# Sparse attention, routed experts and a gated output on one core: GpSimd's tile sums and stores at other places, gathers of 96 rows, a shorter rounding in routing, and the last output products in another order

## The chip, the cores and the metric

One core of a Trainium2 chip. The time is that of one execution on the device, in microseconds (us), and of several runs the median is taken. TensorE (PE), VectorE (DVE), ScalarE (ACT), GpSimd (POOL) and SyncE (SP, which here only issues transfers) each run their own stream of instructions and wait for one another through semaphores.

## What is computed

```python
# 4 batches x 8 heads, 576 tokens, head_dim 64; then 2304 tokens of 512
scores = q @ k.T / 8
scores = where(scores >= max(scores) - tau, scores, -1e9)
attn = exp(scores - max) / (sum + 1e-9)
x = (attn @ v) as rows of 512, one a token
# 8 experts, one for each token
logits = x @ w_gate; e = argmax(logits); gate = max of softmax(logits)
x = gate * (relu(x @ w1[e]) @ w2[e])
# gated output
out = ((x @ w_a) * (x @ w_b)) @ w_out      # d_ff 1536
```

## The kernel before

All products are exact to about float32: each operand is split into a high part (rounded by ACT, `..._hi`) and a low part (the rest, subtracted by DVE or POOL, `..._lo`), and PE runs three matmuls for one product (`three`, L1017 to L1019; L1153 to L1155 for the output products).

**Attention and routing (to about 322 us).** Attention writes the tokens' rows to DRAM (`token_rows`) and leaves the expert logits in SBUF. `routing` then works out for each token its place in the order of the experts: `pos` (L807), `hi`, the block of 128 places in which it lies, and `lo`, the place in the block. From `hi` come `high_hot` (L817) and POOL's `digits` (L835), from `lo` the one-hot `lane_hot` (L821); PE turns them into the list of tokens in order (L758), which is `places` in SBUF, and once more by rows for DRAM (L1164).

**Experts (to about 603 us).** The ordered tokens are worked in windows of one expert each, 270 or 342 wide; here there are nine. For each window POOL gathers up to 342 token rows with three indirect transfers of 128, 128 and 86 rows (`gather_rows`, L1470), all on one semaphore `s_rows`; SP has loaded the window's list of tokens (L1029) before that. PE transposes the rows (`transposes`, L1088): four groups of 128 columns (k = 0 to 3), each of three pieces (r = 0 to 2), into two PSUM banks that are used in turn. ACT and DVE take high and low parts (L1191, L1302), so that group k + 2 can be written only when DVE has read group k. The window's rows are transposed during the window before, only the first window's stand alone. POOL also takes the low parts of half the weights of the next expert (`split_lo`, L1464, four a time), right behind a gather, and DVE those of the other half (L1296). PE runs its windows in a loop over the experts, which jumps back between two experts.

**Gated output (from about 603 us).** Three tiles (n) of 768 tokens times 12 chunks (f) of 128 of d_ff make 36 steps q. In a step PE runs seven products of 2x2-blocked sub-matrices (`product`, 42 matmuls of 384 columns) for chunk q and then `down(q - 1)`, 18 matmuls of 512 columns in six groups s, which adds the chunk before to the six output banks. For this, sums are needed: of the chunk's weights (`chunk_sums(q + 2)`, POOL L1550, L1552, L1555), of the next tile (`tile_sum`, POOL L1539, four a tile) and of the products (ACT L1245, DVE L1347 to L1361, POOL L1584 and L1586). DVE multiplies a by b (L1364), ACT and DVE split the result (L1278, L1368). The low parts of chunk q + 1 are DVE's L1315 in the middle of step q. POOL runs in its written order:

```python
for q in range(STEPS):
    n, f = q // FC, q % FC
    if q + 2 < STEPS:
        chunk_sums(q + 2)
    ...                                    # L1584, L1586
    if n + 1 < MTILES and f in (4, 5, 7, 8):
        tile_sum(n + 1, (4, 5, 7, 8).index(f))
    if n and f == 1:
        store(n - 1)
```

`tile_sum` j = 2 overwrites what unit 3 of the low parts of the tile reads, and waits for it (`s_tile_lo`); DVE takes that unit at the end of step f = 7 (L1308). At a tile's end the six output banks are scaled by ACT (four) and DVE (two) into `out_sb`, which lies over `tile_y`, and POOL stores them with six indirect transfers (`store`, L1564). SP may load the next tile into `tile_y` only when they have landed. At the very end nothing is left but scaling and storing the last tile.

## Time and profile before

| | |
|---|---|
| median of three runs | 1053.5 us (1052.43 to 1053.58) |
| the profiled execution, its own time | 1050.4 us |
| its span | 1048.7 us |
| mean granted TensorE clock | 0.975 |
| busy: PE / DVE / ACT / POOL | 92% / 65% / 49% / 49% of the span |

The profile is one execution. Shares of busy time are means over three stages with different limits, so what matters is each place at which PE stands still, and what ended each of those waits.

### The profile page before, as it was taken

To read this page: it belongs to the slowest core of one execution; us is meant where nothing else is said; L and a number is where in the kernel's file an instruction comes from. 1 tells how busy PE (TensorE), PEld (TensorE's weight loads), DVE (VectorE), ACT (ScalarE), POOL (GpSimd) and SP (SyncE) were. 2 spreads that over 40 slices of the span, in tenths; PEclk is the share of its full clock that TensorE was granted. 3 is DMA by queue.
4 is the path that set the end of the run, shared out by engine and by line. 5 is a ranking of instruction groups with operands and counts; after the bars stand their busy time and mean duration, and the time that the engine had idled before them with its cause. 6 is when DMAs were issued, how large, how long until landed. Compare 5 with 4: busy or idle time off the path is not lost.

```text
span 1048.7 us, 19388 instructions
## 1 busy us (share of the span) xinstructions
PE 966.0 (92%) x6596; PEld 846.2 (81%) x6597; DVE 677.0 (65%) x1230; ACT 515.5 (49%) x900; POOL 513.6 (49%) x376
## 2 busy tenths in 40 slices
PE   4899999999973998999998999999999989999995
PEld 4676667667653998999988889988989989989994
DVE  6888888888845233432344665877767878666652
ACT  5877777778751244444444433433434433433331
POOL 4444444544342705554437645655575655655433
PEclk9999999999995998999999999999999999999998
DMA  4131322333413334445555133122241212221201
GB/s 170 52 116 61 134 79 84 106 103 110 176 53 116 128 109 144 175 165 195 208 204 192 60 117 122 62 71 80 61 179 63 81 57 74 101 81 64 88 1 61
DMA packets 39282, 112.80 MB, mean 108 GB/s; under 512 B 9711, under 2 KB 23812, under 8 KB 35260
## 3 DMA queue, kind: packets, MB, share of 16 engines
q1 hardware_dynamic: 26172, 77.48, 21.4%
q0 software_dynamic: 7872, 28.53, 7.8%
q10 hardware_dynamic: 5184, 6.10, 1.7%
q8 instruction: 29, 0.48, 0.2%
q14 instruction: 25, 0.20, 0.1%
HBM read 97.36 MB, written 14.72 MB: 107 GB/s over the span
## 4 chain that ended last, share of the span: by engine, by line
PE 53%; issue 4%; POOL 4%; DVE 4%; DMA 2%; ACT 1%; ACTq 1%; SPq 0%; POOLq 0%; DVEq 0%
PE bank L1017 13%; PE bank L1018 13%; PE bank L1019 13%; PE bank L1154 5%; PE bank L1153 5%; PE bank L1155 5%; POOL weights_lo L1464 2%; PE bank L1088 1%; DMA weights_raw<-in_w 1%; DVE weights_lo L1296 1%; DMA rows<-token_rows,ordered_token 1%; DVE out_weights_lo L1315 1%; DVE chunk_lo L1315 1%; POOL tile_sums L1539 1%; DMA next_window_tokens<-ordered_tokens 1%
## 5 line engine op out<-in xcount | busy, mean ns | idle before, releaser
L1017 PE MATMUL bank<-tile_hi,chunk_hi 128*128 128x384 f32 x504 | 171.7, 341 | 11.2 <-DVE sum L1355 10.5
L1019 PE MATMUL bank<-tile_hi,chunk_lo 128*128 128x384 f32 x504 | 170.5, 338 | 0.0
L1018 PE MATMUL bank<-tile_lo,chunk_hi 128*128 128x384 f32 x504 | 170.5, 338 | 0.0
L280 POOL TENSOR_TENSOR qk_lo<-raw_qk,qk_hi 128x704 fp32r<-128x704 f32 (+2 forms) x45 | 74.7, 1662 | 138.8 <-ACT qk_hi L512 138.8
L1320 DVE SCALAR_TENSOR_TENSOR h_lo<-bank,h_hi 128x270 fp32r<-128x270 f32 (+1 forms) x72 | 31.7, 452 | 150.3 <-ACT h_hi L1216 150.3
L491 ACT ACTIVATE exp<-scores,negmax_tau 128x576 f32<-128x576 f32 x144 | 103.3, 744 | 47.6 <-DVE negmax_tau L587 46.7
L587 DVE TENSOR_REDUCE negmax_tau<-scores 128x1 f32<-128x576 f32 x144 | 105.1, 755 | 21.8 <-PE scores L341 20.7
L1550 POOL TENSOR_TENSOR chunk_sums<-chunk_raw 128x512 f32<-128x512 f32 x36 | 64.1, 1780 | 91.2 <-DVE chunk_lo L1315 79.3
L1017 PEld LDWEIGHTS bank<-tile_hi,chunk_hi 128*128 128x128 f32 x504 | 94.5, 188 | 15.6 <-DVE sum L1355 12.7
L607 DVE SCALAR_TENSOR_TENSOR probs<-scores,thresh,exp 128x576 f32<-128x576 f32 x128 | 100.0, 814 | 7.1 <-DVE thresh L594 3.1
L1245 ACT COPY product<-bank 128x384 f32<-128x384 f32 x72 | 34.6, 480 | 140.3 <-PE bank L1019 140.3
L1017 PE MATMUL bank<-x_hi,weights_hi 128*128 128x270 f32 (+1 forms) x288 | 88.2, 306 | 9.4 <-issue 5.8
L1018 PEld LDWEIGHTS bank<-tile_lo,chunk_hi 128*128 128x128 f32 x504 | 94.5, 188 | 1.3
L1019 PEld LDWEIGHTS bank<-tile_hi,chunk_lo 128*128 128x128 f32 x504 | 94.6, 188 | 0.0
L1470 POOL DMA_INDIRECT rows<-token_rows,next_window_tokens x27 | 32.1, 1189 | 127.3 <-DMA next_window_tokens<-ordered_tokens 117.0
L1017 PE MATMUL bank<-h_hi,weights_hi 128*128 128x270 f32 (+1 forms) x288 | 88.0, 306 | 3.2 <-DVE h_lo L1320 3.2
L1278 ACT CAST ab_hi<-ab 128x768 fp32r<-128x768 f32 x36 | 30.1, 837 | 117.5 <-DVE ab L1364 117.5
L1018 PE MATMUL bank<-x_lo,weights_hi 128*128 128x270 f32 (+1 forms) x288 | 87.4, 303 | 0.0
L1019 PE MATMUL bank<-x_hi,weights_lo 128*128 128x270 f32 (+1 forms) x288 | 87.3, 303 | 0.0
L1584 POOL TENSOR_TENSOR b_sb<-sum,product 128x384 f32<-128x384 f32 x36 | 46.5, 1290 | 80.5 <-ACT product L1245 80.5
L1019 PE MATMUL bank<-h_hi,weights_lo 128*128 128x270 f32 (+1 forms) x288 | 85.7, 297 | 0.0
L1018 PE MATMUL bank<-h_lo,weights_hi 128*128 128x270 f32 (+1 forms) x288 | 85.6, 297 | 0.0
(201 smaller groups left out, 2538.7 us busy)
## 6 DMA issues: line engine op xcount, KB each, us to landing
chunk_raw<-in_w SPq DMA_DIRECT2D x36, 768.0 KB, 4.3
weights_raw<-in_w SPq DMA_DIRECT2D x8, 2048.0 KB, 8.0
weights_raw<-in_w POOLq DMA_DIRECT2D x8, 2048.0 KB, 7.9
raw_qk<-in_qk SPq DMA_DIRECT2D x15, 1040.0 KB, 5.1
values<-in_vg SPq DMA_DIRECT2D x16, 392.0 KB, 3.2
tile_y<-ordered_yT SPq DMA_DIRECT2D x3, 1536.0 KB, 7.5
token_rows<-work SPq DMA_DIRECT2D x16, 256.0 KB, 2.5
ordered_yT<-y ACTq DMA_DIRECT2D x7, 540.0 KB, 4.3
```

The costliest lines, as they stand in the source:

```text
L280: nc.gpsimd.tensor_tensor(lo[b][:, c0:c1], raw[b][:, c0:c1], hi[b][:, c0:c1].bitcast(F32), ALU.subtract).then_inc(s_split, 1)
L491: nc.scalar.activation(expd[g % 2][:, :], score_cols(g), ACT.Exp, bias=negmax[:, g % SLOT, 0:1]).then_inc(s_exp, 1)
L587: nc.vector.tensor_reduce(negmax[:, g % SLOT, 0:1], score_cols(g), AX.X, ALU.max, negate=True).then_inc(s_neg, 1)
L607: nc.vector.scalar_tensor_tensor(masked(g), score_cols(g), thresh[:, g % SLOT:g % SLOT + 1], expd[g % 2][:, :], ALU.is_ge, ALU.mult, accum ...
L1017: nc.tensor.matmul(out, wh, ah, start=first, stop=False)
L1018: nc.tensor.matmul(out, wh, al, start=False, stop=False)
L1019: return nc.tensor.matmul(out, wl, ah, start=False, stop=last)
L1153: nc.tensor.matmul(o_ps[s][:, :], gh[q % 2][:, cols], wh[:, :], start=(f == 0), stop=False)
L1154: nc.tensor.matmul(o_ps[s][:, :], gh[q % 2][:, cols], wl[:, :], start=False, stop=False)
L1155: last = nc.tensor.matmul(o_ps[s][:, :], gl[q % 2][:, cols], wh[:, :], start=False, stop=(f == FC - 1))
L1550: nc.gpsimd.tensor_tensor(sums[:, 0:2, :, :], b12_b22, b11_b12, ALU.subtract).then_inc(s_w3sum, 1)
L1584: nc.gpsimd.tensor_tensor(b_sb[:, 0:HT], u2[:, :], p5[:, :], ALU.add).then_inc(s_b2, 1)
```

## The change

Six edits. (1) In routing, `hi` and `lo` come from adding and subtracting a large constant, which rounds `pos` to whole blocks, in place of comparing with all 18 block bounds and counting; `hi` is then 128 times the block, and the table that it is compared with (R_HIGH) is multiplied by 128 as well. (2) The third gather of each window reads 96 rows, ten of them unused. (3) The three gathers have a semaphore each, and the first two groups of transposes go piece by piece, both groups of a piece once it has landed. (4) The third and fourth sum of the next tile are issued in steps f = 8 and 9 in place of 7 and 8. (5) A tile's six stores are issued three in step f = 1 and three in f = 2. (6) In the last two steps half of the output groups are held back, and the last two chunks are added bank by bank, bank 0 first; the last chunk's a*b lies in a buffer of its own.

```diff
+GATHER_ROWS = [-(-n // 32) * 32 for n in GROUP_ROWS]
...
+BY_BLOCKS = 1.5 * 2.0 ** 23 * P
...
-                step(nc.vector.tensor_tensor(above[:, :, :], over_columns(pos[:, :]),
-                                             over_blocks(R_FROM, TB).broadcast_to([P, TB, TB]), ALU.is_ge))
-                step(nc.vector.tensor_reduce(hi[:, :], above[:, :, :], AX.X, ALU.add))
-                nc.vector.scalar_tensor_tensor(lo[:, :], hi[:, :], -float(P), pos[:, :],
-                                               ALU.mult, ALU.add).then_inc(s_low, 1)
+                step(nc.vector.tensor_scalar(above[:, :], pos[:, :], -(P - 1) / 2, BY_BLOCKS, ALU.add, ALU.add))
+                step(nc.vector.tensor_scalar(hi[:, :], above[:, :], BY_BLOCKS, None, ALU.subtract))
+                nc.vector.tensor_tensor(lo[:, :], pos[:, :], hi[:, :], ALU.subtract).then_inc(s_low, 1)
...
+        def ab_parts(q):
+
+            if q < STEPS - 1:
+                return gh[q % 2][:, :], gl[q % 2][:, :]
+            return tuple(x[1][:, 0, :, :].rearrange("p k c -> p (k c)") for x in (tile_hi, tile_lo))
...
-                    sp.wait_ge(s_rows, c * (16 * GROUPS))
+                    for landed in s_rows:
+                        sp.wait_ge(landed, c * 16)
...
+                    def turned(k, r):
+                        n = GROUP_ROWS[r]
+                        return nc.tensor.transpose(x_ps[k % 2][:, r * P:r * P + n], rows[0:n, r, k * P:(k + 1) * P],
+                                                   consts[0:n, C_ID:C_ID + n])
+
                     if ks[0] == 0:
-                        pe.wait_ge(s_rows, (c + 1) * (16 * GROUPS))
-                    for k in ks:
-                        if k >= 2:
+                        for r in range(GROUPS):
+                            pe.wait_ge(s_rows[r], (c + 1) * 16)
+                            for k in ks:
+                                last = turned(k, r)
+                                if r == GROUPS - 1:
+                                    last.then_inc(s_xT, 1)
+                    else:
+                        for k in ks:
                             pe.wait_ge(s_xl, c * KD + k - 1)
-                        for r, n in enumerate(GROUP_ROWS):
-                            last = nc.tensor.transpose(x_ps[k % 2][:, r * P:r * P + n], rows[0:n, r, k * P:(k + 1) * P],
-                                                       consts[0:n, C_ID:C_ID + n])
-                        last.then_inc(s_xT, 1)
+                            for r in range(GROUPS):
+                                last = turned(k, r)
+                            last.then_inc(s_xT, 1)
...
-                transposes(0, (0, 1, 2, 3))
+                transposes(0, (0, 1))
+                transposes(0, (2, 3))
...
-                    if q:
-                        down(q - 1)
-                down(STEPS - 1)
+                    if 0 < q < STEPS - 2:
+                        down(q - 1, 0, MS)
+                    elif q == STEPS - 2:
+                        down(q - 1, 0, MS // 2)
+                    elif q == STEPS - 1:
+                        down(q - 2, MS // 2, MS)
+                        down(q - 1, 0, MS // 2)
+                        pe.wait_ge(s_gl, q + 1)
+                        for s in range(MS):
+                            if s >= MS // 2:
+                                group(q - 1, s)
+                            group(q, s)
...
-                    if q > 1:
+                    if 1 < q < STEPS - 1:
                         multiplied_out(act, q - 2)
-                    nc.scalar.copy(gh[q % 2][:, :], g[:, :]).then_inc(s_gh, 1)
+                    nc.scalar.copy(ab_parts(q)[0], g[:, :]).then_inc(s_gh, 1)
...
-                    for r, n in enumerate(GROUP_ROWS):
+                    for r, n in enumerate(GATHER_ROWS):
                         nc.gpsimd.indirect_dma_start(
                             out=rows[0:n, r, :], out_offset=None, in_=xr[:, :],
                             in_offset=bass.IndirectOffsetOnAxis(ap=tokens[0:n, r:r + 1], axis=0),
-                            bounds_check=N - 1, oob_is_err=False).then_inc(s_rows, 16)
+                            bounds_check=N - 1, oob_is_err=False).then_inc(s_rows[r], 16)
...
-                    if n + 1 < MTILES and f in (4, 5, 7, 8):
-                        tile_sum(n + 1, (4, 5, 7, 8).index(f))
-                    if n and f == 1:
-                        store(n - 1)
-                store(MTILES - 1)
+                    if n + 1 < MTILES and f in (4, 5, 8, 9):
+                        tile_sum(n + 1, (4, 5, 8, 9).index(f))
+                    if n and f in (1, 2):
+                        store(n - 1, (f - 1) * MS // 2, f * MS // 2)
+                store(MTILES - 1, 0, MS)
```

On POOL, at the step f = 7 to 8 of a tile. `chunk_sums` are the sums of the chunk after next, `tile_sums` the sum of the next tile, `b_sb` the two additions that end POOL's part of a step. Before:

```order
L1584 TENSOR_TENSOR b_sb<-sum_2837,product_2838 128x384
L1586 TENSOR_TENSOR b_sb<-sum_2839,product_2838 128x384
L1539 TENSOR_TENSOR tile_sums_2834<-tile_sums_2835,tile_y 128x768
L1550 TENSOR_TENSOR chunk_sums_2832<-chunk_raw_2830 128x512
L1552 TENSOR_TENSOR chunk_sums_2832<-chunk_raw_2830,chunk_sums_2832 128x256
L1555 TENSOR_TENSOR chunk_sums_2832<-chunk_raw_2830,chunk_sums_2832 128x256
L1584 TENSOR_TENSOR b_sb<-sum_2837,product_2838 128x384
L1586 TENSOR_TENSOR b_sb<-sum_2839,product_2838 128x384
```

and now:

```order
L1615 TENSOR_TENSOR b_sb<-sum_2837,product_2838 128x384
L1617 TENSOR_TENSOR b_sb<-sum_2839,product_2838 128x384
L1581 TENSOR_TENSOR chunk_sums_2832<-chunk_raw_2830 128x512
L1583 TENSOR_TENSOR chunk_sums_2832<-chunk_raw_2830,chunk_sums_2832 128x256
L1586 TENSOR_TENSOR chunk_sums_2832<-chunk_raw_2830,chunk_sums_2832 128x256
L1615 TENSOR_TENSOR b_sb<-sum_2837,product_2838 128x384
L1617 TENSOR_TENSOR b_sb<-sum_2839,product_2838 128x384
L1570 TENSOR_TENSOR tile_sums_2834<-tile_sums_2835,tile_y 128x768
```

The tile sum stood ahead of the chunk's three sums and now stands behind them and behind the next step's additions.

On PE, at the very end. The operands 2852/2853 with `ab` 2856/2858 are the last chunk but one, 2854/2855 the last; each three rows are one output bank. Before, the last bank of the one and the first of the other:

```order
L1153 MATMUL bank<-out_weights_hi_2852,ab_hi_2856 128x512
L1154 MATMUL bank<-out_weights_lo_2853,ab_hi_2856 128x512
L1155 MATMUL bank<-out_weights_hi_2852,ab_lo_2858 128x512
L1153 MATMUL bank<-out_weights_hi_2854,ab_hi_2857 128x512
L1154 MATMUL bank<-out_weights_lo_2855,ab_hi_2857 128x512
L1155 MATMUL bank<-out_weights_hi_2854,ab_lo_2859 128x512
```

and now, the third to fourth bank:

```order
L1176 MATMUL bank<-out_weights_hi_2854,tile_hi_2843 128x512
L1177 MATMUL bank<-out_weights_lo_2855,tile_hi_2843 128x512
L1178 MATMUL bank<-out_weights_hi_2854,tile_lo_2845 128x512
L1176 MATMUL bank<-out_weights_hi_2852,ab_hi_2856 128x512
L1177 MATMUL bank<-out_weights_lo_2853,ab_hi_2856 128x512
L1178 MATMUL bank<-out_weights_hi_2852,ab_lo_2858 128x512
L1176 MATMUL bank<-out_weights_hi_2854,tile_hi_2843 128x512
L1177 MATMUL bank<-out_weights_lo_2855,tile_hi_2843 128x512
L1178 MATMUL bank<-out_weights_hi_2854,tile_lo_2845 128x512
```

Before, all six banks of the last chunk but one came ahead of all six of the last. Now the first three banks are finished first, and each later bank gets both chunks in turn.

## Rows read from the trace of the kernel before

**Rows 1.** Waits of PE: engine, tile, line <- releaser: us in total, times, longest.

```profile
PE bank L1017 <- DVE sum L1355: 10.5, 7, 2.2
PE bank L1088 <- DMA rows<-token_rows,ordered_token: 7.2, 1, 7.2
PE bank L1088 <- DVE x_lo L1302: 4.2, 6, 1.2
```

**Rows 2.** Timeline of DVE in routing: start us, us, engine line op.

```profile
316.61 0.49 DVE L812 TENSOR_TENSOR pos_from<-pos,rules 128x324 f32<-128x324 f32 x1
...
317.67 0.18 DVE L815 SCALAR_TENSOR_TENSOR pos_low<-pos_high,pos 128x18 bf16<-128x18 f32 x1
317.76 0.49 DVE L817 TENSOR_TENSOR high_hot<-rules,pos_high 128x324 bf16<-128x324 bf16 x1
```

**Rows 3.** Timeline of POOL: second and third gather of the first window.

```profile
325.24 1.01 POOL L1470 DMA_INDIRECT rows<-token_rows,ordered_token  x1 [0.30 <-issue]
326.56 1.49 POOL L1470 DMA_INDIRECT rows<-token_rows,ordered_token  x1 [0.30 <-issue]
```

**Rows 4.** From issue to landing, first those of the second gather, then the third.

```profile
DMA to landing us min/median/max: 3.6/3.6/3.6
...
DMA to landing us min/median/max: 7.6/7.6/7.6
```

**Rows 5.** Busy time by stretch: five engines, granted clock, DMA share, GB/s.

```profile
330.00:331.00 1.00, 0.00 (x0) 0.00 (x0) 0.00 (x0) 0.00 (x0) 0.00 (x0) 0.50 0.13 29
```

**Rows 6.** Timeline of PE: three places behind a wait.

```profile
334.21 1.40 PE L1088 MATMUL bank<-constants,rows 128*128 128x128 f32 x6 [7.21 <-DMA rows<-token_rows,ordered_token]
...
396.77 0.59 PE L1017 MATMUL bank<-x_hi,weights_hi 128*128 128x270 f32 x1 [4.42 <-issue]
...
779.30 0.44 PE L1017 MATMUL bank<-tile_hi,chunk_hi 128*128 128x384 f32 x1 [2.25 <-DVE sum L1355]
```

**Rows 7.** Busy time by stretch, behind the wait at 396.77.

```profile
398.00:400.00 2.00, 2.00 (x11) 2.00 (x10) 0.00 (x0) 0.13 (x1) 2.00 (x2) 0.50 0.22 38
```

**Rows 8.** Timelines of POOL and DVE in the fourth window.

```profile
429.91 9.46 POOL L1464 TENSOR_TENSOR weights_lo<-weights_raw,weights_hi 128x1024 fp32r<-128x1024 f32 x4
...
437.61 2.85 DVE L1296 TENSOR_TENSOR weights_lo<-weights_raw,weights_hi 128x1024 fp32r<-128x1024 f32 x1
```

**Rows 9.** Timeline of POOL in the gated output, steps f = 4 of tile 0 to f = 4 of tile 1.

```profile
658.43 1.02 POOL L1586 TENSOR_TENSOR b_sb<-sum,product 128x384 f32<-128x384 f32 x1
...
681.46 1.02 POOL L1586 TENSOR_TENSOR b_sb<-sum,product 128x384 f32<-128x384 f32 x1
...
692.97 1.02 POOL L1586 TENSOR_TENSOR b_sb<-sum,product 128x384 f32<-128x384 f32 x1
698.78 1.87 POOL L1539 TENSOR_TENSOR tile_sums<-tile_sums,tile_y 128x768 f32<-128x768 f32 x1 [4.78 <-DVE tile_lo L1308]
...
742.33 1.02 POOL L1586 TENSOR_TENSOR b_sb<-sum,product 128x384 f32<-128x384 f32 x1
...
774.91 1.30 POOL L1550 TENSOR_TENSOR chunk_sums<-chunk_raw 128x512 f32<-128x512 f32 x1
...
802.38 1.02 POOL L1586 TENSOR_TENSOR b_sb<-sum,product 128x384 f32<-128x384 f32 x1
```

**Rows 10.** Timeline of DVE: a chunk's low parts in steps f = 2 and 3 of tile 1.

```profile
774.38 3.26 DVE L1315 TENSOR_TENSOR chunk_lo<-chunk_raw,chunk_hi 128x512 fp32r<-128x512 f32 x2
...
788.41 1.02 DVE L1315 TENSOR_TENSOR chunk_lo<-chunk_raw,chunk_hi 128x512 fp32r<-128x512 f32 x2
```

**Rows 11.** Timeline of POOL at the end: first and last of six stores.

```profile
1034.61 0.99 POOL L1564 DMA_INDIRECT out<-out_sb,ordered_token  x1 [6.80 <-ACT out_sb L1254]
...
1041.03 0.98 POOL L1564 DMA_INDIRECT out<-out_sb,ordered_token  x1 [0.30 <-issue]
```

**Rows 12.** The chain that ended last, one output matmul of step 35.

```profile
1028.24 0.23 PE bank L1153
```

**Rows 13.** Transfers in the window 755:810, SP's load of a tile.

```profile
tile_y<-ordered_yT SPq DMA_DIRECT2D x1, 1536.0 KB, 7.5
```

More of the change, by code:

```diff
@@ L81 @@
 C_COLS = 248
-R_TRI, R_LANE, R_FROM, R_HIGH, R_DIGITS = 0, 128, 256, 274, 292
+R_TRI, R_LANE, R_HIGH, R_DIGITS = 0, 128, 274, 292
 R_COLS = 328
+BY_BLOCKS = 1.5 * 2.0 ** 23 * P
 def at_least(eng, sem, value):
@@ L719, in routing @@
         pos = buf("pos", [P, TB])
-        above = buf("pos_from", [P, TB, TB])
+        above = buf("pos_by_blocks", [P, TB])
         hi = buf("pos_high", [P, TB])
@@ L1062, in _ @@
                 sp.dma_start(places_dram.rearrange("(h q) o -> h (q o)", q=P), place_rows[:, :]).then_inc(s_stored, 16)
-                sp.wait_ge(s_rows, 16 * GROUPS)
+                for landed in s_rows:
+                    sp.wait_ge(landed, 16)
                 sp.dma_start(w_raw[:, 0:8, :], io["w"][1, :, 0:8]).then_inc(s_raw1, 16)
@@ L1140, in product, with down @@
                     last.then_inc(s_p, 1)
-                def down(q):
+                def down(q, first, end):
                     n, f = q // FC, q % FC
@@ L1149, in down, with group @@
                         pe.wait_ge(s_os_dve, (MS - SCALED_BY_ACT) * n)
-                    wh, wl = wo_hi[q % 3], wo_lo[q % 3]
-                    for s in range(MS):
-                        cols = slice(s * P, (s + 1) * P)
-                        nc.tensor.matmul(o_ps[s][:, :], gh[q % 2][:, cols], wh[:, :], start=(f == 0), stop=False)
-                        nc.tensor.matmul(o_ps[s][:, :], gh[q % 2][:, cols], wl[:, :], start=False, stop=False)
-                        last = nc.tensor.matmul(o_ps[s][:, :], gl[q % 2][:, cols], wh[:, :], start=False,
-                                                stop=(f == FC - 1))
-                        if f == FC - 1:
-                            last.then_inc(s_o, 1)
-                    if f < FC - 1:
-                        last.then_inc(s_down, 1)
+                    for s in range(first, end):
+                        last = group(q, s)
+                    if end == MS and f < FC - 1:
+                        last.then_inc(s_down, 1)
+                def group(q, s):
+                    f = q % FC
+                    (high, low), wh, wl = ab_parts(q), wo_hi[q % 3], wo_lo[q % 3]
+                    cols = slice(s * P, (s + 1) * P)
+                    nc.tensor.matmul(o_ps[s][:, :], high[:, cols], wh[:, :], start=(f == 0), stop=False)
+                    nc.tensor.matmul(o_ps[s][:, :], high[:, cols], wl[:, :], start=False, stop=False)
+                    last = nc.tensor.matmul(o_ps[s][:, :], low[:, cols], wh[:, :], start=False, stop=(f == FC - 1))
+                    if f == FC - 1:
+                        last.then_inc(s_o, 1)
+                    return last
                 for t in range(TB):
@@ L1367, in chunk @@
                     dve.wait_ge(s_gh, q + 1)
-                    nc.vector.tensor_tensor(gl[q % 2][:, :], g[:, :], gh[q % 2][:, :].bitcast(F32),
-                                            ALU.subtract).then_inc(s_gl, 1)
+                    high, low = ab_parts(q)
+                    nc.vector.tensor_tensor(low, g[:, :], high.bitcast(F32), ALU.subtract).then_inc(s_gl, 1)
                     unit = tile_unit_at(q)
@@ L1556, in chunk_sums, with store @@
                                             ).then_inc(s_w3sum, 1)
-                def store(n):
-                    for s in range(MS):
+                def store(n, first, end):
+                    for s in range(first, end):
                         if s < SCALED_BY_ACT:
@@ L1630, in program @@
         rows = nc.alloc_sbuf_tensor_at("rows", [P, GROUPS, DM], F32, offset=work_at)
-        s_rows = sem("rows_loaded")
+        s_rows = [sem(f"rows_loaded{r}") for r in range(GROUPS)]
         buf("split_weights", [P, 2 * 16 * 512])
@@ L1667, in routing_rules @@
     c[:, R_LANE:R_LANE + P] = np.arange(P)
-    c[:, R_FROM:R_FROM + TB] = P * np.arange(1, TB + 1)
-    c[:, R_HIGH:R_HIGH + TB] = np.arange(TB)
+    c[:, R_HIGH:R_HIGH + TB] = P * np.arange(TB)
     r = np.arange(P)
```

## The prediction

> **What bounds the kernel now.** I read the page's busy shares first: PE is busy for nearly the whole span and every other engine far less, so time can be won only where PE stands still, or behind its last matmul. The table of PE's waits says where that is. The largest entry is the wait of the products on DVE's sum L1355, 10.5 us in seven pieces; one wait of 7.2 us is for the first window's gathered rows, and six waits for DVE's x_lo make 4.2 us [rows 1]. The timelines of PE, POOL and DVE around these places then show what is late. The reader is to see three things in them.
>
> First, of the first window's gathers the second lands 3.6 us after its issue, the third 7.6 us, though it is the smaller one [rows 4], and its instruction takes 1.49 us on POOL against 1.01 [rows 3]. While it alone is under way the transfers' share is 0.13 [rows 5], which is two of sixteen engines. Second, in the gated output a step takes 11.51 us (681.46 to 692.97), also where a tile sum stands behind the step's last addition: 658.43 to 681.46 is two such steps and 23.03 us [rows 9]. It is longer where something stands ahead of the chunk's sums. The tile sum at 698.78 first waits 4.78 us for DVE and then takes 1.87 us [rows 9]. The chunk's sums then run while DVE takes the next chunk's low parts, two of which take 3.26 us in such a step and 1.02 us in a free one [rows 10]. L1355 stands behind these on DVE, and PE waits for it, 2.25 us in the step behind the stores [rows 6]. Third, at the end POOL's six stores, 1.28 us apart (1034.61 to 1041.03), outlast PE and ACT [rows 11].
>
> **The change part by part.**
>
> *Rounding in routing.* L812 to L817 goes from 316.61 to 317.76, 1.15 us. Up to L815 two wide operations take 1.06 us, 0.53 each, of which 0.49 is the operation and 0.04 its semaphore; L817 follows L815 by 0.09 us [rows 2]. Now both are operations on 128x18, 0.18 us as L815 is: 0.22 + 0.22 + 0.09 = 0.53 us. All that follows hangs on it, up to the first gather. Gain 0.6 us, between 0.4 and 0.7.
>
> *The gather of 96 rows.* The trace has no gather of 96 rows. The nearest rows are that of 128, which lands in 3.6 us, and that of 86, 7.6 us [rows 4]. What speaks for the first is the share of 0.13: the small one is slow by its spread over engines and not by its bytes, and 96 divides by 16 as 128 does. I take 3.6 us, a gain of 4.0 us in the one place where PE waits for rows; the bounds are nothing and 4.0. A rule of the Trainium skill bears on this step (page "DMA: Bandwidth & Descriptors", section "Why a DMA increments its semaphore by 16 and not by 1"): a transfer is spread over the largest number up to 16 that divides its partitions, so 86 gives two engines and 96 gives sixteen. By that rule the term is the full 4.0 us, by the share of 0.13 alone it could be anything down to 0.
>
> The instruction on POOL also falls from 1.49 to about 1.01 us [rows 3]. In the windows that 0.48 us stands ahead of four low parts of weights, 9.46 us in a block, and DVE's L1296 comes out from under it late, 2.85 us for one [rows 8]; x_lo follows on DVE and PE waits for that [rows 1]. In three windows (the fourth, seventh and eighth by the timeline) PE waits so, each for at least that long: 3 x 0.48 = 1.4 us. The bounds are 0, if another wait takes over, and seven windows, 3.4 us.
>
> *Transposes piece by piece.* In the first window six transposes take 1.40 us [rows 6]. ACT's first high part needs three of them behind the landing before, and one now, since the other two pieces were there already: 2 x 0.23 = 0.5 us less. In later windows bank 0 is ready some two transposes later than before, but there eight output products, 3 us, lie between these transposes and the pair that needs DVE's answer, so I cost it at nothing; without that cover it would be 0.2 us a window, 1.6 us.
>
> *Tile sums at f = 8 and 9.* Their two steps and the two behind them take 742.33 - 692.97 = 49.36 us for four, against 4 x 11.51 = 46.04 [rows 9]: 3.3 us lost a tile. The sums now stand where those of f = 4 and 5 stand, behind the last addition, where two steps take 23.03 us. Their wait is over by then (unit 3 is taken at the end of f = 7, unit 4 at the end of f = 8), and their readers come in the next step. The whole loss goes, for two tiles: 6.6 us. The bounds are 3.3 and 6.6.
>
> *Stores in two halves.* From 742.33 to 802.38 are five steps and 60.05 us [rows 9], 2.5 us above 57.55. With six stores the chunk's sums start at 774.91 [rows 9], behind DVE's start on the low parts at 774.38 [rows 10]. With three they start 3 x 1.28 = 3.8 us sooner [rows 11], at 771.1, and last about 3.3 us, to 774.4: just clear. The other half does the same a step later. Gain 2.5 us for each of two tiles, 5.0 us; the bounds are 2.0, if the halves still graze DVE, and 5.0. What is late next is SP's load of tile 2, which waits for all stores: about 4 us later than before, it takes 7.5 us at most [rows 13], and its first reader is two steps off. The next chunk's load stands behind it on SP and is issued later still. Cost nothing, with 5 us of cover.
>
> *The end.* The same 36 matmuls come behind the last products and cover the same chain through ab, its high and its low part; only a half of six groups moves from ahead of the last products to behind them, which leaves 9 x 0.23 = 2.1 us between the last two steps' products, twice what DVE's L1361 needs. The first bank is finished nine matmuls earlier against the end, 9 x 0.23 = 2.1 us [rows 12]. POOL's stores are the chain from there on [rows 11], the fourth to sixth bank are scaled before their turn, and so the end comes 2.05 us sooner. The bounds are 1.0, if the last bank is late, and 2.1.
>
> The sum: 0.6 + 4.0 + 1.4 + 0.5 + 6.6 + 5.0 + 2.0 = 20.1 us. Against the profiled execution's own 1050.4 us that is 1030.3 us. It lies 3.1 us below the median of the runs shown, 1053.5 us, so I forecast 1053.5 - 20.1 = 1033.4 us.
>
> **The rivals.**
>
> *The gather is no quicker.* If the third gather is slow for coming last and not for its 86 rows, its 4.0 us and the 1.4 us in the windows fall away: 1038.8 us. The share of 0.13 speaks against it. Chance 0.06.
>
> *The lock of POOL and DVE comes back in another step.* The tile sum at f = 8 and 9 now lies on DVE's product L1364 and its high and low part, and the three stores leave no slack. If one of them still pushes L1355 past its time in each step concerned, half of the 11.6 us stays: 1039.2 us. Against it are the 23.03 us for two steps with the same order [rows 9]. A rule of the Trainium skill (page "SBUF — State Buffer", section "SBUF: two separate sides") says that a VectorE operation with two SBUF inputs and a GpSimd operation lock each other out for a whole instruction. By that rule each moved sum costs DVE up to 1.9 us wherever it stands, four times, and the tile sums would gain nothing if DVE had no idle time in these steps. Chance 0.10.
>
> *PE's clock rises earlier.* PE idles for less of the time ahead of the first window; the granted clock is 0.50 there [rows 5]. If the first window starts at the full clock, its matmuls there take half the time. Behind the wait at 396.77 the clock was low at least until 400, 3.2 us [rows 6, 7], half of which is lost; a first window may take twice as long to get back, and I put the bound at 3 us: 1030.4 us. Chance 0.08.
>
> *Slower.* The loop of the windows gets two more waits in each of its bodies. PE once waited 4.42 us for nothing that the profile shows, where the loop jumps back [rows 6], and the granted clock then was 0.50, the 1.2 GHz of its two levels, still at 398 to 400 [rows 7]. If such a wait came with each later jump back and cost 4.4 us and half of 3.2 us at the low clock, 6 us, six more would be 36 us and give 1069 us; from the fourth on, 24 us, the kernel would be slower than before. It came once only in this trace. Chance 0.01.
>
> *The edits do nothing that PE feels*, since each of these waits hides another just behind it: 1053 us. Each place has a step beside it without the edit's cause, which runs at 11.51 us, so this has 0.01.
>
> **How the numbers follow.** The forecast has a chance of 0.74. With each term short (gather 3.0, windows 0, tiles 5.6, stores 3.5, end 1.0, the rest 0.8) it gains 13.9 us, 1039.6; with windows 3.4 and the clock 3.0 it gains 25.3, 1028.2. The range of 1028.5 to 1040 takes in the first three rivals at their own times and leaves out their mixtures. About 0.2% (2 us) is what a measurement of this kernel tells from no change: faster 0.98, within it 0.01, slower 0.01.
>
> **What would show it.** In the changed profile: the third gather landing about 3.6 us after its issue with its instruction at 1.0 us; no wait of PE over 0.5 us for DVE's third sum (L1386 of the changed kernel) in steps f = 2, 8 and 9, and steps of 11.5 us throughout; two low parts in about 1.0 us in all steps; POOL's first store of the last tile 2 us further ahead of PE's end than now. The prediction would be wrong if the third gather still lands after 7 us, if chunk sums start behind DVE's low parts in f = 2 or 9, or if a new wait without a releaser stands in PE's loop.

## The result, and the profile after

The changed kernel takes 1026.22 us, the median of four runs (1023.58 to 1027.79), against 1052.97 us (1052.12 to 1053.58) of four runs of the kernel before: ratio 0.976, 95% interval 0.973 to 0.979, 26.8 us less. The forecast was 1033.4 us and its range began at 1028.5: the direction was right, the gain of 20.1 us too small by 6.7. The profiled execution took 1026.25 us, its span is 1024.6 us, and its mean granted clock 0.978.

To see where the time went I laid PE's starts of the same product in both traces side by side:

| PE's product | before | after | gained so far | in this stretch | forecast |
|---|---|---|---|---|---|
| first of the first window | 338.69 | 333.60 | 5.1 | 5.1 | 5.1 |
| first of the gated output | 608.13 | 597.63 | 10.5 | **5.4** | **1.4** |
| last matmul | 1036.03 | 1013.89 | 22.1 | 11.6 | 11.6 |
| end of the span | 1048.7 | 1024.6 | 24.1 | 2.0 | 2.0 |

So three of the four stretches came out as forecast to 0.1 us, and the windows between them gave 4.0 us more. PE's waits in the changed kernel, the largest first where they belong to the edits (columns as in [rows 1]):

```profile
PE bank L1023 <- issue: 5.6, 5, 4.1
...
PE bank L1023 <- DVE h_lo L1351: 4.6, 5, 2.2
...
PE bank L1092 <- DVE x_lo L1333: 3.2, 4, 1.2
PE bank L1092 <- DMA rows<-token_rows,ordered_token: 1.6, 3, 0.8
...
PE bank L1023 <- DVE sum L1386: 0.5, 1, 0.5
```

The wait for DVE's third sum, 10.5 us in seven pieces before, is 0.5 us, and that for the rows 1.6 us where it was 7.2 [rows 1]. DVE in routing, then POOL's second and third gather of the first window (start us, us, engine, line, operation):

```profile
316.83 0.18 DVE L814 TENSOR_SCALAR pos_by_blocks<-pos 128x18 f32<-128x18 f32 x1
317.05 0.18 DVE L815 TENSOR_SCALAR pos_high<-pos_by_blocks 128x18 f32<-128x18 f32 x1
317.26 0.18 DVE L816 TENSOR_TENSOR pos_low<-pos,pos_high 128x18 bf16<-128x18 f32 x1
317.35 0.49 DVE L817 TENSOR_TENSOR high_hot<-rules,pos_high 128x324 bf16<-128x324 bf16 x1
...
324.83 1.01 POOL L1501 DMA_INDIRECT rows<-token_rows,ordered_token  x1 [0.30 <-issue]
326.14 0.97 POOL L1501 DMA_INDIRECT rows<-token_rows,ordered_token  x1 [0.30 <-issue]
```

From L814 to L817 it is 0.52 us (forecast 0.53, before 1.15 [rows 2]). The third gather's instruction takes 0.97 us where it took 1.49 [rows 3], and its time from issue to landing is

```profile
DMA to landing us min/median/max: 3.4/3.4/3.4
```

against 7.6 us [rows 4]. PE then turns the first two groups piece by piece, each pair of transposes behind the landing of its piece, and the first product stands at 333.60:

```profile
327.00 0.69 PE L1092 MATMUL bank<-constants,rows 128*128 128x128 f32 x2 [0.42 <-DMA rows<-token_rows,ordered_token]
328.45 0.69 PE L1092 MATMUL bank<-constants,rows 128*128 128x128 f32 x2 [0.77 <-DMA rows<-token_rows,ordered_token]
329.54 0.55 PE L1092 MATMUL bank<-constants,rows 86*128 86x86 f32 x2 [0.40 <-DMA rows<-token_rows,ordered_token]
...
333.60 0.59 PE L1023 MATMUL bank<-x_hi,weights_hi 128*128 128x270 f32 x1 [1.17 <-DVE x_lo L1333]
```

In the gated output the end of POOL's part of a step is L1617. Here it stands in steps f = 8, 9 and 10 of the first tile, with the moved sums behind it in two of them:

```profile
693.97 1.02 POOL L1617 TENSOR_TENSOR b_sb<-sum,product 128x384 f32<-128x384 f32 x1
694.95 1.85 POOL L1570 TENSOR_TENSOR tile_sums<-tile_sums,tile_y 128x768 f32<-128x768 f32 x1
...
705.48 1.02 POOL L1617 TENSOR_TENSOR b_sb<-sum,product 128x384 f32<-128x384 f32 x1
706.46 1.84 POOL L1570 TENSOR_TENSOR tile_sums<-tile_y,tile_sums 128x768 f32<-128x768 f32 x1
...
716.99 1.02 POOL L1617 TENSOR_TENSOR b_sb<-sum,product 128x384 f32<-128x384 f32 x1
```

The steps are 11.51 us apart, as the free ones were before [rows 9], and the sums no longer wait for DVE. In the next tile, steps f = 0 to 2, it is the same around the stores: POOL's L1617 three times and its chunk's sums of f = 2, and then DVE's two low parts of that step, which take 1.02 us and not 3.26 [rows 10]:

```profile
740.02 1.01 POOL L1617 TENSOR_TENSOR b_sb<-sum,product 128x384 f32<-128x384 f32 x1
...
751.52 1.01 POOL L1617 TENSOR_TENSOR b_sb<-sum,product 128x384 f32<-128x384 f32 x1
...
757.24 1.31 POOL L1581 TENSOR_TENSOR chunk_sums<-chunk_raw 128x512 f32<-128x512 f32 x1
...
763.02 1.01 POOL L1617 TENSOR_TENSOR b_sb<-sum,product 128x384 f32<-128x384 f32 x1
```

```profile
760.56 1.02 DVE L1346 TENSOR_TENSOR chunk_lo<-chunk_raw,chunk_hi 128x512 fp32r<-128x512 f32 x2
```

At the end POOL's first store starts 3.5 us ahead of PE's last matmul, at 1013.89; before it was 1.4 us ahead (1034.61 [rows 11], 1036.03). First and last of the six:

```profile
1010.40 0.99 POOL L1595 DMA_INDIRECT out<-out_sb,ordered_token  x1 [6.80 <-ACT out_sb L1285]
...
1016.82 0.98 POOL L1595 DMA_INDIRECT out<-out_sb,ordered_token  x1 [0.30 <-issue]
```

What is left to explain is the windows. There the first low part of DVE in a window stands beside POOL's block of four. In the seventh and eighth window before (first the two of DVE, then POOL's blocks):

```profile
523.94 4.01 DVE L1296 TENSOR_TENSOR weights_lo<-weights_raw,weights_hi 128x1024 fp32r<-128x1024 f32 x1
...
552.29 5.62 DVE L1296 TENSOR_TENSOR weights_lo<-weights_raw,weights_hi 128x1024 fp32r<-128x1024 f32 x1
...
517.39 9.47 POOL L1464 TENSOR_TENSOR weights_lo<-weights_raw,weights_hi 128x1024 fp32r<-128x1024 f32 x4
...
547.37 9.46 POOL L1464 TENSOR_TENSOR weights_lo<-weights_raw,weights_hi 128x1024 fp32r<-128x1024 f32 x4
```

and after:

```profile
516.86 2.01 DVE L1327 TENSOR_TENSOR weights_lo<-weights_raw,weights_hi 128x1024 fp32r<-128x1024 f32 x1
...
543.21 5.75 DVE L1327 TENSOR_TENSOR weights_lo<-weights_raw,weights_hi 128x1024 fp32r<-128x1024 f32 x1
...
508.35 9.44 POOL L1495 TENSOR_TENSOR weights_lo<-weights_raw,weights_hi 128x1024 fp32r<-128x1024 f32 x4
...
538.41 9.46 POOL L1495 TENSOR_TENSOR weights_lo<-weights_raw,weights_hi 128x1024 fp32r<-128x1024 f32 x4
```

An operation that takes 1.21 us alone ends each time 1.1 us behind the end of POOL's whole block (526.86 and 527.95; 517.79 and 518.87), so its length is how early it ran into the block. In the seventh window that is 2.0 us less after, and PE gains 1.7 us there; in the eighth it is no less, and PE loses 1.0; the ninth gains 2.5. Such a long low part stands in five windows before, the fourth to the eighth (2.85, 1.92, 2.55, 4.01 and 5.62 us), and in three after (2.65, 2.01 and 5.75 us, in the fourth, seventh and eighth). PE waits behind it for h_lo or x_lo; in the eighth window, before and after:

```profile
558.32 0.39 PE L1017 MATMUL bank<-h_hi,weights_hi 128*128 128x270 f32 x1 [1.70 <-DVE h_lo L1320]
...
549.36 0.39 PE L1023 MATMUL bank<-h_hi,weights_hi 128*128 128x270 f32 x1 [2.21 <-DVE h_lo L1351]
```

### The profile page after: what moved, and what is told of

It is laid out like the page before. It is cut to its first block, busy times and chain, and to the rows that moved or that the text cites. A ratio compares the mean times of both kernels' runs of the same rounds, so it can differ in the third digit from the quotient of the medians.

```text
span 1024.6 us, 19397 instructions
## 1 busy us (share of the span) xinstructions
PE 962.3 (94%) x6596; PEld 844.7 (82%) x6597; DVE 666.5 (65%) x1230; ACT 516.4 (50%) x900; POOL 511.8 (50%) x376
## 3 DMA queue, kind: packets, MB, share of 16 engines
q0 software_dynamic: 4832, 28.71, 8.0%
## 4 chain that ended last, share of the span: by engine, by line
PE 56%; POOL 3%; issue 3%; DMA 2%; DVE 1%; ACTq 1%; ACT 1%; SPq 0%; POOLq 0%; DVEq 0%
PE bank L1023 14%; PE bank L1025 14%; PE bank L1024 14%; PE bank L1177 5%; PE bank L1176 5%; PE bank L1178 5%; POOL weights_lo L1495 2%; PE bank L1092 1%; DMA weights_raw<-in_w 1%; DMA next_window_tokens<-ordered_tokens 1%; ACTq L953 1%; DVE weights_lo L1327 1%; POOL out L1595 0%; DMA chunk_raw<-in_w 0%; DMA rows<-token_rows,ordered_token 0%
## 5 line engine op out<-in xcount | busy, mean ns | idle before, releaser
L1501 POOL DMA_INDIRECT rows<-token_rows,next_window_tokens x27 | 27.5, 1019 | 123.4 <-DMA next_window_tokens<-ordered_tokens 113.0
```

## The experiments

Each stretch of windows below is from the first window's first product to the gated output's first product, in the profiled execution: 269.4 us before, 264.0 after.

**One part of the change undone or done alone.** First the gathers: `a86` is the changed kernel with 86 rows, `b96` the kernel before with 96.

```diff
-GATHER_ROWS = [-(-n // 32) * 32 for n in GROUP_ROWS]
+GATHER_ROWS = GROUP_ROWS
```

> The changed kernel with its third gather back at 86 rows, all else kept. Theory A (what the windows won hangs on the gather): the third gather lands after 7.3 to 7.7 us again, the first window starts 3.5 to 4 us later, POOL's block of weights starts 0.5 us later in each window, and the gain of 5.4 us between the first window's start and the gated output falls below 2 us: about 1026.2 + 4 + 4 = 1034. Theory B (the windows won by the granted clock and by chance of the waits, whatever the gather): the windows keep their 5.4 us, and only the first 3.5 to 4 us go: about 1030.

Measured: 1033.21 us (1031.78 to 1035.36), ratio 0.986 (0.983 to 0.988). The first window's first product is at 337.59, 4.0 us later than in the changed kernel, the windows take 265.6 us.

> The kernel before with the third gather at 96 rows and nothing else. Theory A: 4.0 us at the first window and 4 to 5 us in the windows, about 1053 - 8.5 = 1044.5. Theory B: 4.0 us and little more, about 1049. My prediction's terms, 4.0 + 1.4, give 1047.6.

Measured: 1040.57 us, ratio 0.992 (0.990 to 0.994), first product at 334.96 (3.7 us sooner than before), windows 261.7 us, 7.7 less than in the profile of before.

The gather of 96 rows is worth 3.7 to 4.0 us in front of the windows, as forecast. Within them one profile each gives 1.6 us (`a86` against the changed kernel) and 7.7 us (`b96` against before), both above the forecast 1.4 but far apart. `a86` kept 3.8 of the 5.4 us, where theory A had expected less than 2; one profile of each kernel is too rough for this term, which is why the changed kernel was profiled again.

`awhole` takes the transposes piece by piece back: PE waits for all three landings and turns k = 0 and then k = 1.

```diff
                     if ks[0] == 0:
+                        for landed in s_rows:
+                            pe.wait_ge(landed, (c + 1) * 16)
+                    for k in ks:
...
-                            pe.wait_ge(s_rows[r], (c + 1) * 16)
```

> The changed kernel with the transposes of the first two groups in the order of before (all three gathers awaited first, then group 0, then group 1). The term of 0.5 us for the first window goes; if the pieces between the gathers are what brought the clock up sooner (0.8 us in the first window), that goes too: 1026.7 or 1027.5. If the order within the windows costs something (bank 0 later by two transposes), some of it is given back there.

Measured: 1027.19 us (1025.77 to 1028.97), ratio 0.979 (0.977 to 0.982); first product at 334.08, 0.48 us later than in the changed kernel (forecast 0.5), windows 263.9 us. The pieces are not what made the windows shorter.

`bboth` is the kernel before with the moved tile sums and the halved stores, `bend` the kernel before with the new order at the end. Their edits are those of the change.

> The kernel before with only the tile sums at f = 8 and 9 and the stores in two halves. The terms were 6.6 + 5.0 = 11.6 us, the two traces gave 11.8: about 1053 - 11.7 = 1041.3, with every step of the gated output at 11.5 us but the first two. The rival that the two share their gain with other edits gives less than 9 us.

Measured: 1037.14 us, ratio 0.988 (0.986 to 0.990). From the gated output's first product to PE's last matmul it gains 11.7 us on the kernel before; windows 268.8 us.

> The kernel before with only the other order of the last output products. The term was 2.05 us, and the two traces gave 2.0: a ratio of 0.998, with the end of the span 2.0 us nearer to PE's last matmul and all else as before. Rival: the last bank is late on VectorE and a part of it is lost, 1 us.

Measured: 1045.55 us (10 runs), ratio 0.997 (0.995 to 0.9995). From PE's last matmul to the span's end it is 10.64 us where it was 12.67, so 2.0 us; windows 266.0 us.

**The changed kernel once more**, unchanged, on another chip, to see how far a stretch of one profile moves by itself.

> The changed kernel itself, on the chip of the next runs. Its ratio to the kernel before should be 0.976 again. What is asked is how far the stretch of the windows (from the first window's first product to the first product of the gated output) varies between two profiles: theory A says it is 261.5 to 264.5 us with gathers of 96 rows (three profiles so far: 264.0, 261.7, 263.9) and 265.5 to 269.5 with 86 (269.4, 265.6, 268.8). One profile of 266 or more would speak against a cause in the gather.

Measured: 1023.77 us (1023.32 to 1027.13), ratio 0.978 (0.976 to 0.981); windows 262.0 us. So the four profiles with 86 rows last (before, `a86`, `bboth`, `bend`), whose other edits are those of the change, give 269.4, 265.6, 268.8 and 266.0, mean 267.5; the four with 96 rows (the changed kernel twice, `b96`, `awhole`) give 264.0, 262.0, 261.7 and 263.9, mean 262.9. These groups do not overlap. They differ by 4.6 us, with a 95% interval of 1.8 to 7.4 by their scatter; the pair of profiles above happened to show 5.4.

**Other numbers of rows.** `a88` and `a92` gather 88 and 92 rows. This is the edit of `a88`; `a92` has 4 in place of 8.

```diff
-GATHER_ROWS = [-(-n // 32) * 32 for n in GROUP_ROWS]
+GATHER_ROWS = [-(-n // 8) * 8 for n in GROUP_ROWS]
```

> The changed kernel with a third gather of 88 rows, 8 times 11, for its landing time. If the spread goes by the largest divisor up to 16, eight engines carry 11 rows each, the transfers' share is about 0.5 at its peak and it lands in 3.7 to 4.3 us. If what counts is that the rows are a multiple of 16 or not, it lands after 7 us, as 86 rows do.

> The changed kernel with a third gather of 92 rows, 4 times 23. By the largest divisor four engines carry 23 rows each: 86 rows on two engines took 7.6 us, some 0.13 us for each of 43 rows beyond 2 us, so 23 rows land in about 5 us. If 88 rows were quick for being a multiple of 8 and all else is slow, it is 7 us or more.

Measured, one run each: 1027.12 and 1028.75 us, windows 264.4 and 265.7 us. The third gather's instruction takes 1.07 and 1.06 us and lands after 3.5 and 3.6 us; with 86 rows last it was 1.49 and 7.1 (`a86`). For 92 rows I had counted on about 5 us, since 92 divides by 4 and not by 8. That missed: 92 rows are as quick as 88. The expectation for 88 rows had its divisor wrong, too: the largest one up to 16 is 11 and not 8. And the windows of `a92` take 265.7 us, as long as those of `a86`, although its third gather lands quickly and costs POOL only 0.1 us more than one of 96 rows. So the windows do not follow the number of rows alone; what they do follow is shown below.

**Is it POOL's instruction or the landing?** The two come together in the change. `apad` separates them: the changed kernel, with a small direct transfer issued behind the gathers.

```diff
+                    pool.dma_start(pad[:, :], xr[0:1, :]).then_inc(s_pad, 16)
```

(Each window's gathers also wait for the transfer of the window before.)

> The changed kernel, with one more direct transfer of 2 KB issued by GpSimd behind each window's three gathers, into a row that nobody reads. GpSimd's stay ahead of its block of low parts grows by some 0.6 to 0.9 us a window (a direct transfer's instruction is 0.59 us and the step between two issues 0.3), more than the 0.5 us by which the 96-row gather's instruction is shorter than the 86-row one's; the landing of the rows stays at 3.4 to 3.8 us. Theory A (the windows are quicker since GpSimd's instruction is shorter and its block earlier): the stretch of the windows goes from 262 to 264 us back to 267 us or more, and the time is 4 to 6 us above the changed kernel, ratio to before about 0.981 to 0.984. Theory B (the windows are quicker since the third gather lands sooner, on which SyncE's next token list waits): the stretch stays at 262 to 265 us and the time within 1.5 us of the changed kernel, ratio about 0.977 to 0.979.

Measured: 1029.85 us (1027.48 to 1030.71), ratio 0.981 (0.978 to 0.984); windows 267.1 us. The rows land as in the changed kernel (3.3, 3.7 and 6.1 us as minimum, median and maximum of all gathers). In its trace the transfer takes 0.55 us between the gathers and the block, and DVE's low part is long again in the seventh window (first POOL, then DVE):

```profile
511.09 0.55 POOL L1507 DMA_DIRECT2D pad_row<-token_rows  x1
511.66 9.46 POOL L1497 TENSOR_TENSOR weights_lo<-weights_raw,weights_hi 128x1024 fp32r<-128x1024 f32 x4
...
517.62 4.59 DVE L1329 TENSOR_TENSOR weights_lo<-weights_raw,weights_hi 128x1024 fp32r<-128x1024 f32 x1
```

From the start of the third gather to the block it is 1.58 us (510.08 to 511.66) where the changed kernel has 1.00 and `a86` 1.52. In this one profile the windows take 3 to 5 us more than in the two of the changed kernel, with the rows landing quickly: theory A. Of the longer time 0.8 us lies at the very end and not in the windows (11.44 us from PE's last matmul to the span's end, where the changed kernel has 10.68).

> The changed kernel with the gather of 86 rows in place of 96, issued first of the three and not last. Its instruction keeps its 1.49 us, so GpSimd's block of low parts starts as late as with 86 rows last; but its landing, 7.1 us, now runs beside the other two gathers, so that all rows have landed about 2.6 us sooner than with 86 rows last (2 x 1.31 us between issues). Theory A (GpSimd's instruction): the stretch of the windows stays at 266 to 269 us, only the first window gains 2.6 us, time about 1030.5. Theory B (the landing): the stretch is 262 to 264.5 us as with 96 rows, time about 1026.5. Both: first window's first product at about 335.

```diff
-                    for r, n in enumerate(GATHER_ROWS):
+                    for r in (2, 0, 1):
+                        n = GATHER_ROWS[r]
```

Measured: 1034.08 us (1033.78 to 1036.42), ratio 0.987 (0.984 to 0.989); windows 268.3 us, first product at 336.82. The windows again agree with theory A, but as a test of the landing the run failed: issued first, the 86 rows land after 7.5 us, and the two gathers of 128 behind them after 6.5 and 5.6 us, where the second took 3.6 in the kernel before [rows 4]. Only 0.8 us of the expected 2.6 was won in front of the windows, and the time is 3.6 us above the expected 1030.5.

**Where does the half microsecond go?** In the changed kernel a window's gathers wait for the list of its tokens. That list stands on SP behind the load of the lower weights, and this load waits for DVE's low parts of the window before. `hoist` (the changed kernel) and `bhoist` (the kernel before, 86 rows) issue an expert's first token list ahead of the load.

```diff
-                    load_places(c0 + n, 0 if last else first_row(sp, e + 1, 1))
...
-                        sp.wait_ge(s_wlo1, 4 * (e + 2))
...
+                        load_places(c0 + 1, first_row(sp, e, 2))
+                        lower_weights(e + 1)
```

> The changed kernel with SyncE's queue in another order: in each expert the list of the next window's tokens is loaded ahead of the weights, not behind them, so that GpSimd's gather and its block of four low parts start as soon as the transposes are done. Theory A (what PE loses in the windows is VectorE's low parts of weights locked out by GpSimd's block, and the clock that falls behind these waits): the block starts some 9 us earlier, VectorE's first low part takes 1.2 us in every window, the waits of PE on h_lo and x_lo (8 us) and the half clock at about 552 go: 5 to 9 us less than the changed kernel, a ratio to the kernel before of about 0.970. Rival: the gather and the block then meet VectorE's x_lo and h_lo instead, and the waits only move: within 2 us of the changed kernel.

Measured: 1019.95 us (1019.06 to 1020.68), ratio 0.974 (0.972 to 0.976), 3.8 us below the changed kernel (`again`) on the same chip, and the ranges do not meet. Windows 257.7 us. Its trace, the gather and the block of POOL in one window and DVE's low part behind it:

```profile
495.57 1.06 POOL L1513 DMA_INDIRECT rows<-token_rows,next_window_tokens  x1 [11.91 <-PE bank L1104]
...
499.25 9.45 POOL L1507 TENSOR_TENSOR weights_lo<-weights_raw,weights_hi 128x1024 fp32r<-128x1024 f32 x4
...
516.16 1.22 DVE L1339 TENSOR_TENSOR weights_lo<-weights_raw,weights_hi 128x1024 fp32r<-128x1024 f32 x1
```

and the same gather of the changed kernel, a window later:

```profile
534.75 1.06 POOL L1501 DMA_INDIRECT rows<-token_rows,next_window_tokens  x1 [15.60 <-DMA next_window_tokens<-ordered_tokens]
```

The gather now waits for PE to have used the rows and no longer for the list, POOL's block is over 7.5 us before DVE begins, and DVE's part takes 1.22 us in the seventh and eighth window alike. PE's waits for h_lo in the windows fall from 4.6 to 2.2 us and those for x_lo from 3.5 to 2.4. I had expected these waits to go altogether and 5 to 9 us with them; 3.8 came. All of the rows land later here (median 6.9 us, where the changed kernel has 3.8), and yet these windows are the shortest: PE does not wait for the landing in them.

> The kernel before with only SyncE's other order of the token list and the weights; the gathers keep their 86 rows. Theory A (the wait in the windows is VectorE locked out by GpSimd's block, whose start is what counts): VectorE's first low part falls from 4.0 and 5.6 us in the seventh and eighth window to 1.2, and the stretch of the windows from 269 to 259 to 263 us: 6 to 10 us less, a ratio of 0.990 to 0.994. Theory C (the gathers of 86 rows cost in the windows by their landing, which PE waits for, and not by the block): the stretch stays above 265 us.

Measured: 1040.81 us (1040.28 to 1044.62), ratio 0.990 (0.987 to 0.994); windows 260.1 us, with 86 rows, where the kernel before has 269.4. With the list out of the way the two profiles are 2.4 us apart in the windows (260.1 to 257.7), 0.4 us in PE's idle time and 2.0 in its busy time. That is no more than profiles of like kernels differ by.

**All profiles together.** PE's idle time in the windows, and the time by which DVE's low parts of weights took longer than 1.21 us, added up over them (us, one profile each):

| kernel | windows | PE idle | DVE above 1.21 |
|---|---|---|---|
| before | 269.4 | 15.4 | 10.9 |
| `bboth` | 268.8 | 16.0 | 9.2 |
| `a86first` | 268.3 | 16.0 | 10.4 |
| `apad` | 267.1 | 14.2 | 9.8 |
| `bend` | 266.0 | 15.1 | 6.7 |
| `a92` | 265.7 | 13.8 | 9.2 |
| `a86` | 265.6 | 14.2 | 9.7 |
| `a88` | 264.4 | 12.4 | 7.4 |
| changed kernel | 264.0 | 12.7 | 6.8 |
| `awhole` | 263.9 | 13.5 | 5.5 |
| `again` | 262.0 | 12.1 | 5.5 |
| `b96` | 261.7 | 12.0 | 4.6 |
| `bhoist` | 260.1 | 10.7 | 0 |
| `hoist` | 257.7 | 10.3 | 0 |

By and large long windows go with long low parts, whatever the rows and their landing; `a92` is among the long ones in both.

## Why the prediction missed

**Rounding (0.6), the 96-row gather (4.0), the pieces (0.5): right.** Together 5.1 us, measured 5.1; apart, L814 to L817 0.52 us, the gather 3.7 to 4.0, the pieces 0.48.

**The windows (1.4): this step failed, in size.** The step was "in three windows PE waits so, each for at least that long: 3 x 0.48 = 1.4 us". The mechanism was the right one: POOL's instruction stands ahead of the block, DVE comes out from under the block late, PE waits for DVE; `apad` brings it back in its one profile (3 to 5 us) with 0.58 us of POOL alone. The pair of profiles shows 5.4 us, the mean over eight 4.6, against an upper bound of 3.4 that I had drawn by counting 0.48 in each of seven windows. How far above 1.4 it lies stays rough: by medians of the same set, less what was won in front of the windows, the gather of 96 rows gives 4.4 us (before to `b96`) and 2.5 (`a86` to `awhole`).

The three windows were the right ones, but the price was not. Behind the long low part PE waited 0.48, 1.37 and 2.61 us in the fourth, seventh and eighth window before, and 0.31, 0 and 2.97 us after: 0.2 and 1.4 us less, then 0.4 more, and not 0.48 less in each. Another 1.1 us is a wait for h_lo in the ninth that is gone. Two things were left out. First, a delay is not paid and done with. In the kernel before DVE's low parts of the seventh window ended at 532.54; SP's load and list came behind, the gather at 543.18, the block at 547.37, and DVE's next low part ran 4.5 us into it:

```profile
543.18 1.06 POOL L1470 DMA_INDIRECT rows<-token_rows,next_window_tokens  x1 [14.96 <-DMA next_window_tokens<-ordered_tokens]
```

The end of one window's low parts thus sets the next window's block, a loop that goes around once a window. Measured from a window's first product, the block came after 4.6, 5.7, 4.7, 5.8 and 7.4 us before the change (fourth to eighth window) and after 4.3, 5.0, 2.2, 4.1 and 7.4 us with it: up to 2.5 us earlier, and in the last not at all. `hoist` and `bhoist` show that it is this loop: with the list taken out of it the long low parts are gone, whatever the rows. Second, a wait can be followed by a low clock, and I priced the wait alone. Behind the wait at 396.77 the granted clock was 0.50 [rows 7], the 1.2 GHz level. Of the 4.6 us, 2.6 are PE's idle time (means 15.2 and 12.6) and 2.0 its busy time (means 252.3 and 250.3). The matmuls are the same, so the 2.0 lie in how fast they ran; in single profiles the busy times of the two groups touch (250.9 to 254.1, 249.7 to 251.4), so this second part is less sure than the first.

**Tile sums (6.6) and stores (5.0): right.** Every profile with these edits gains 3.3 us a tile in the first and 2.5 us a tile in the second, 11.6 to 11.7 in all. Without them `bend` has, within 0.1, the 427.9 us of before from the gated output's first product to PE's last matmul, but `b96` has 1.6 us more and `bhoist` 3.2: there the wait behind the stores was followed by 3.4 us at a granted clock of 0.50, once and twice (at 912.8 in `b96`, at 770.4 and 917.2 in `bhoist`). Against such executions these two edits are worth more than 11.6 us.

By the Trainium skill (page "SBUF — State Buffer", section "SBUF: two separate sides") a VectorE operation with two SBUF inputs and a GpSimd operation lock each other out for a whole instruction. The low parts of 4.01 and 5.62 us agree in that DVE is held back, but not in for how long: each began inside the third of POOL's four operations of 2.4 us and ended only 1.1 us behind the fourth, so it was held for more than one instruction. The same rule, as a rival against the moved sums, did not come true: the steps with the moved sums took 11.51 us.

**The end (2.0): right**, 2.0 us in the changed kernel and in `bend`.

**The base.** Of the 7.2 us missed 4.0 are the windows'. The rest is the step from the profiled execution to the median, and this step failed, too: had either been right, forecast and range would have lain 3 to 4 us lower, and the range would have held the measured time. The sum gave 1030.3 us for the profiled execution and 1033.4 us for the median, since that of before lay 3.1 us under its median, and I carried this distance over. The changed kernel's profiled execution lay on its median. So the medians differ by 26.8 us where the two profiles differ by 24.1. In later sets of 7 to 13 runs, on three chips, the median of before was 1048.7, 1048.7, 1051.5 and 1048.9 us, and beside the second of them the changed kernel was 24.9 us quicker, which is nearer to what the profiles explain. In the thirteen executions of the kernel before in that set the time follows the mean granted clock: 1051.3 to 1052.0 us at 0.973, 1045.6 to 1047.0 at 0.978 to 0.980. That may also be what lay between the profiled execution and the median here; it isn't shown. In the working of the range, the gain of 25.3 us is 25.1 by the terms named there (20.1 + 2.0 + 3.0).

**The rivals.** The gather is quicker, so "no quicker" falls. The lock came back in no step. A clock that rises earlier in the first window isn't shown: from its first product to the 28th it is 6.24 us before, 5.46 after, but 4.86 in `bboth`, which changes nothing ahead of it; the granted clock stayed at 0.50 for 6.2 us behind the first product before, 4.5 after and 3.1 in `bboth`. The wait without a releaser where PE's loop jumps back is there once, as before, 4.13 us at 390.58.

## What to carry to other kernels

Where two engines run at each other's pace, ask what the late one releases: if that comes round to the same place in the next turn, a delay of half a microsecond can grow from turn to turn, and the price of a wait is its length and the low clock that may follow it. Look for the transfer that stands in a queue behind another's wait; issuing the small list first brought another 3.8 us on top of this change. And a single profile of a stretch with many small waits moved by 2 to 4 us between kernels whose edits lie elsewhere, so a term of that size wants several.

## What the runs showed of the hardware

- A gather of 86 rows takes 1.49 us on POOL and lands after 7.1 to 7.6 us, one of 88 after 3.5 (1.07 us), of 92 after 3.6 (1.06), of 96 after 3.4 (0.97), all as the last of three. The Trainium skill (page "DMA: Bandwidth & Descriptors", section "Why a DMA increments its semaphore by 16 and not by 1") has a transfer spread over the largest number up to 16 that divides its partitions, so two engines for 86: the share of 0.13 agrees [rows 5]. By the same rule it would be eleven engines for 88, four for 92 and sixteen for 96. These landings show no such steps, and with 92 rows the share was 0.35 from 329 to 330, behind the second gather's landing, where four of sixteen engines could give 0.25 at most.
- The gathers' queue has 7872 packets before and 4832 after for about the same bytes (28.53 and 28.71 MB); with 88 or 92 rows it has 4992. So 86 rows also cost some 300 more packets a window.
- With the 86 rows issued first, the three gathers of the first window land after 7.5, 6.5 and 5.6 us (`a86first`), the second and third being those of 128 rows.
- DVE's low part of weights, 1.21 us alone, took up to 5.75 us beside POOL's block of four, and ended about 1.1 us behind the whole block in the seventh and eighth window of both kernels.
